# Experts of a fused attention and mixture-of-experts kernel: six row gathers ahead of the first scatter in place of five, and the rows' transpose beside the other transposes, one tile ahead

### Which function is being tuned?

```python
do_compute = x @ w_skip > 0
xc = x[do_compute]
logits = xc @ w_gate
e_idx = np.argmax(logits, axis=1)
for e in range(E):                      # 8 experts, 512 -> 1024 -> 512
    mask = e_idx == e
    h = np.maximum(xc[mask] @ w1[e], 0.0)
    y[mask] = gate_w[mask, None] * (h @ w2[e])
out[do_compute] = xc + y                # the other rows stay x
```

### What was edited?

The gather of tile 5 is issued before the first scatter, and the loop on GpSimd is scatter of n, gather of n + 6. On TensorE `transpose_rows` moves from behind `up` to behind the transposes of `h_sb`, and turns the rows of two tiles further; in the first tile it also runs in its old place. `xT` is then written a tile ahead, so ScalarE must know that `up` has read it: a new semaphore `xT_free` is stepped by the first product of `add_parts`, which stands behind `up` on TensorE's queue. `take(pe, xT_set)` moves with the transpose. On VectorE `rows` stands ahead of `result` in the loop.

```diff
@@ GpSimd
-            for par in (0, 1, 0, 1, 0):
+            for par in (0, 1, 0, 1, 0, 1):
                 gather(par)
-            scatter(0)
-            gather(1)
             pool.wait_ge(counts_done, 1)
             half = half_tiles(pool)
             with pool.Fori(0, half - 2) as i:
-                for par in (1, 0):
+                for par in range(2):
                     scatter(par)
-                    gather(1 - par)
-            for par in (1, 0, 1):
+                    gather(par)
+            for par in (0, 1, 0, 1):
                 scatter(par)
@@ ScalarE
             def copy_rows():
                 take(act, xtr_done)
+                take(act, xT_free)
                 s.activation(xT[:, :], bank[5][:, 0:P], ACT.Copy).then_inc(xT_set, 1)
@@ VectorE
             dve.sem_inc(part_set, 3)
+            dve.sem_inc(xT_free, 1)
...
                     hidden()
+                    rows(par, i + 2)
                     result(par, i)
-                    rows(par, i + 2)
                     keep_rows(2 * i + 4 + par, par)
             for par in range(2):
                 hidden()
+                dve.sem_inc(xs_set, 1)
                 result(par, half - 2)
-                dve.sem_inc(xs_set, 1)
@@ TensorE
-            def add_parts():
+            def add_parts(frees=True):
                 take(pe, part_set)
                 take(pe, y_taken)
                 for c in range(GROUPS):
                     last = mm(...)
+                    if c == 0 and frees:
+                        last.then_inc(xT_free, 1)
                 last.then_inc(sum_done, 1)
 
             def tile(e, before):
-                take(pe, xT_set)
                 up(e)
-                transpose_rows()
+                if before is None:
+                    transpose_rows()
                 add_parts()
...
                 last.then_inc(htr_done, 1)
+                take(pe, xT_set)
+                transpose_rows()
...
             transpose_rows()
-            add_parts()
+            add_parts(False)
+            take(pe, xT_set)
             for e in range(EXP):
...
-            add_parts()
+            add_parts(False)
             take(pe, hT_set)
             for half in range(2):
                 down(EXP - 1, half)
-            add_parts()
+            add_parts(False)
```

More of the change, by code:

```diff
@@ L269, in sparse_attention_moe_kernel @@
     xT_set = sem("xT_set")
+    xT_free = sem("xT_free")
     up_done = sem("up_done")
```

### Where does the old version spend its time?

How to read it: one execution, slowest core, us unless ns; L and a number is a source line. 1 busy time by engine, 2 the same in 40 slices (tenths; PEclk the granted TensorE clock), 3 DMA queues, 4 the chain that set the end, 5 groups by cost and what they waited for, 6 DMA issues and landing times.

```text
span 497.8 us, 10511 instructions
## 1 busy us (share of the span) xinstructions
PE 460.6 (93%) x3901; PEld 344.6 (69%) x3901; DVE 221.8 (45%) x531; ACT 192.5 (39%) x407; POOL 88.0 (18%) x136
## 2 busy tenths in 40 slices
PE   8799997777998979879999999999999999999995
PEld 7678775643444434568888888888888888888884
DVE  5677775622132222435555564443314544333332
ACT  8565653001222212414555545343324434333332
POOL 6856551030434434300000000000000000000000
PEclk9999997799999999989999999999999999999999
DMA  8999985879977089092000000200000002000002
GB/s 225 250 322 326 285 313 188 313 279 393 394 250 281 24 321 375 17 369 95 0 3 0 21 22 0 93 35 0 0 9 33 0 0 84 0 0 0 0 0 84
DMA packets 30626, 67.27 MB, mean 135 GB/s; under 512 B 3400, under 2 KB 9552, under 8 KB 30592
## 3 DMA queue, kind: packets, MB, share of 16 engines
q1 hardware_dynamic: 28960, 64.49, 38.0%
q0 software_dynamic: 1344, 1.76, 1.1%
q10 hardware_dynamic: 288, 0.52, 0.3%
HBM read 60.03 MB, written 7.73 MB: 136 GB/s over the span
## 4 chain that ended last, share of the span: by engine, by line
PE 56%; DMA 1%; DVE 0%; issue 0%; ACT 0%; DVEq 0%; POOLq 0%; SPq 0%
PE bank L1382 9%; PE bank L1384 9%; PE bank L1383 9%; PE bank L1363 9%; PE bank L1361 9%; PE bank L1362 9%; PE bank L1345 1%; DMA xrow<-x_rows 1%; PE bank L1063 1%; DMA x_rows<-y_out,sidx 0%; DVE x_sb L1022 0%; DVE stage L1033 0%; ACT x_sb L710 0%; DVEq L322 0%; POOLq L322 0%
## 5 line engine op out<-in xcount | busy, mean ns | idle before, releaser
L1382 PE MATMUL bank<-w_r,ghi 128*128 128x512 f32 x192 | 76.7, 399 | 0.0
L1383 PE MATMUL bank<-w_r,ghi 128*128 128x512 f32 x192 | 75.9, 395 | 0.0
L1384 PE MATMUL bank<-w_r,glo 128*128 128x512 f32 x192 | 75.9, 395 | 0.0
L1361 PE MATMUL bank<-x_sb,w_r 128*128 (+1 forms) x192 | 75.2, 392 | 0.7 <-DVE x_sb L1022 0.7
L1363 PE MATMUL bank<-x_sb,w_r 128*128 (+1 forms) x192 | 75.8, 395 | 0.0
L1362 PE MATMUL bank<-x_sb,w_r 128*128 (+1 forms) x192 | 75.1, 391 | 0.0
L1042 DVE TENSOR_TENSOR act_g<-act_g,clipped 128x512 f32<-128x512 f32 x48 | 33.3, 693 | 77.3 <-ACT clipped L728 77.3
L727 ACT ACTIVATE act_g<-bank,minus_c 128x512 f32<-128x512 f32 x48 | 33.0, 688 | 87.1 <-DVE clipped L1040 87.1
L1044 DVE TENSOR_TENSOR glo<-act_g,ghi 128x512 fp32r<-128x512 f32 x48 | 33.2, 693 | 34.8 <-ACT ghi L731 34.8
L731 ACT ACTIVATE ghi<-act_g 128x512 fp32r<-128x512 f32 x48 | 30.3, 632 | 37.7 <-DVE act_g L1042 22.8
L1040 DVE TENSOR_SCALAR clipped<-bank 128x512 f32<-128x512 f32 x48 | 33.0, 687 | 26.6 <-PE bank L1363 26.6
(11 more groups left out here) (172 smaller groups left out, 570.2 us busy)
## 6 DMA issues: line engine op xcount, KB each, us to landing
w_f<-w SPq DMA_DIRECT2D x64, 512.0 KB
v_sb<-vW SPq DMA_DIRECT2D x8, 585.0 KB, 6.8
w_f<-w_in SPq DMA_DIRECT2D x8, 512.0 KB, 7.9
w_f<-w_out SPq DMA_DIRECT2D x8, 512.0 KB, 9.3
k_raw<-kT SPq DMA_DIRECT2D x8, 400.0 KB, 6.7
q_sb<-qT SPq DMA_DIRECT2D x16, 192.0 KB, 8.9
x_rows<-x_pair SPq DMA_DIRECT2D x8, 384.0 KB, 5.6
out<-stage SPq DMA_DIRECT2D x12, 256.0 KB, 2.2
```

Of the source, the lines that this page charges most:

```text
L1361: mm(bank[f % 2][:, :], hi, x_hi, start=(c == 0), stop=False)
L1382: mm(bank[4 + i][:, :], hi, w_hi, start=(f == 0), stop=False)
L1383: mm(bank[4 + i][:, :], hi, w_lo, start=False, stop=False)
L1384: last = mm(bank[4 + i][:, :], lo, w_hi, start=False, stop=(f == F2C - 1))
```

### What were the times without the change?

| | |
|---|---|
| median of 3 runs | 497.96 us (495.97 to 499.59) |
| the profiled execution | 499.5 us, span 497.8 us |
| mean granted clock of TensorE | 0.978 |
| busy: TensorE, VectorE, ScalarE, GpSimd | 93%, 45%, 39%, 18% of the span |
| attention and routing | 0 to 107 us |
| experts | 107 to 208 us |
| dense block | 208 to 498 us |

### What was expected?

It took gathers behind scatters to hold the expert tiles at 5.16 us against TensorE's own 4.57. Terms 7.3 - 0.7 + 1.0 - 0 - 0.8 - 0.9 = 5.9 us gained took 497.96 to 492.0, range 488.8 to 496.4.

### What happened to the run time?

Run time went down by 1.0%.

The changed kernel takes 492.9 us in the median of 20 runs, the kernel before 497.06 in 20 runs beside it. The ratio is 0.9898 with a 95% interval of 0.9872 to 0.9924: about 5 us less. (Some executions of either kernel are several us longer than the others, and every ratio here leaves them out, so it can differ from that of the medians.) The forecast was 492.0, faster by over 1% as the likeliest class. The profiled execution took 492.58 us with a span of 490.9.

What follows compares the result with a forecast made beforehand.

Steps and rivals of the forecast that it cites:

- the gather: Expert tiles 2 to 17: one more gather ahead removes TensorE's 5.6 us wait and 1.7 of clock fall, 7.3 us gained.
- the joined transposes: Rows' transpose joined to the `h_sb` pair in each tile: 1.0 us gained, bounds 0 and 2.7.
- the start: Tiles 0 and 1: `up` of tile 1 begins later and the clock may fall, 0.8 us lost, bounds 0.1 and 4.
- the instructions: Straight tiles of experts 3 to 7 wait for fetched code: 0.9 us lost, bounds 0 and 4.1.
- the other 2.2 us of the 9.5: Tiles 2 to 17: part of the 9.5 us above 4.57 a tile, put down to branches and loops, expected to stay.
- The residue: Tiles 2 to 17: one or two late gather chains still miss, 0.7 us lost, bounds 0 and 3.
- `xT_free`: ScalarE's wait to write `xT` until `add_parts` begins: 0, bounds 0 and 0.3 us a tile.
- The end: Last tile and what follows: an extra transpose of stale rows costs 0, and what lies before the last stage stays unchanged.
- Rival B: Gain half lost at the start and to instructions, joined transposes bring nothing: 1.7 us gained, 496.3 us; chance 0.25.
- A: The forecast: the gathers' stalls go and TensorE's 4.57 us a tile is the bound, 490 to 493.9 us; chance 0.58.
- E: The gather isn't what holds TensorE and the stall moves to weights, 497 to 498 us; chance 0.05.
- D: Slower: with rows ahead on VectorE, a late gather holds result, scatter and a later gather, 503 us; chance 0.04.

Runs made afterwards that it cites:

- the repeat: The changed kernel run again, unaltered: 493.25 us, ratio 0.9961 to the kernel before.
- the gathers alone: The kernel before with only GpSimd's order changed, six gathers ahead of the first scatter: 488.34 us, ratio 0.9832 to the kernel before.
- `result` first: The changed kernel with VectorE's order as before, `result` ahead of `rows`: 492.76 us, ratio 0.9958 to the kernel before.
- The late start: The changed kernel with expert 0's tiles keeping the rows' transpose behind `up`, ahead only from tile 1 on: 490.92 us, ratio 0.9929 to the kernel before.
- the transposes alone: The changed kernel with GpSimd's order as before, five gathers ahead: 526.06 us, ratio 1.0604 to the kernel before.
- the code moved: The changed kernel with 48 semaphore steps on TensorE's queue ahead of the first transpose of rows: 496.49 us, ratio 0.9983 to the kernel before.
- thin loads: The changed kernel with loads of expert 7 and the last stage's first half cut to an eighth of their columns, leaving work out: 485.64 us, one execution.
- the warm one: The kernel before with only GpSimd's order changed, plus `keep_busy` 16 in place of 6: 492.41 us, ratio 0.9892 to the kernel before.
- the one moved back: The kernel before with only GpSimd's order changed, plus `keep_busy` 1 in place of 6: 489.54 us, ratio 0.9891 to the kernel before.

### Why was the prediction right, and by which errors?

The time is right because errors of opposite signs nearly cancel, and that is luck. Against the terms of the sum, the gather gave 1.8 us more and the joined transposes 3.6 more. In the first profile the start lost 1.9 more and the instructions 5.8 more, in the repeat 2.7 and 1.9. That makes 3.6 and 6.7 us gained in the experts in place of 5.9; the lengths read from the timelines give 2.3 and 6.0. A sign that the prediction named for being wrong, holes marked "issue" in `down` of experts 3 to 7, came true.

1. **The gather.** Right in mechanism: the idle ahead of the transpose was the gather behind the scatter, and one gather more removes it. The size was 7.3 us and is 9.1 alone (99.7 to 90.6). The step that failed is that the other 2.2 us of the 9.5 "are spread over branches and loops between experts; they stay". They went too. A part had stood in longer rows and not in idle time: `down` of the 16 tiles is 32.4 us long before and 30.8 with the gathers alone. The residue was sized well: the one chain of 150.58 - 140.65 = 9.93 us in the profile after cost TensorE 1.08 us, where I had worked out 1.1 for 9.98.
2. **The joined transposes.** The term is 0.29 us a tile, 4.6 in 16, where I took 1.0 in all and held 2.7 for the most: its bound failed. A third transpose costs the 0.11 I had read (159.92 - 159.44 = 0.48 against 0.37), but what goes is more than the 0.26 of the lone one: `up` hands over to `add_parts` in 1.75 us where it took 1.87 to hand over to the transpose, and the two takes cost nothing. With `result` first a tile takes 4.28 us as well, so the gain isn't VectorE's order. The rule of the Trainium skill (TensorEngine Tiling (Array Packing), Key Properties) that a change of tiling mode drains TensorE, weighed there, pointed the right way.
3. **`xT_free`.** Right, 0: in the profile after, ScalarE's copy to `xT` in the tile shown starts at 157.90, 2.0 us ahead of the next `up` at 159.92, and no quiet tile waits for it.
4. **The start.** The term was +0.8 and is +2.7 in the first profile (15.8 against 13.15) and +3.5 in the second; both inside the bounds of 0.1 and 4. I had both parts, the transpose ahead of `up` and the clock, and took the value near the mild end. The late start shows the first and its clock as 2 to 3 us.
5. **The instructions.** The term was +0.9 and is the largest error. Tile 14 took 3.0 us over 4.3 and tile 17 (188.71 to 198.18) 3.7 more than the 5.75 it takes with the gathers alone, of which 1.4 by the clock that fell behind the hole: 6.7 us, beyond the bound of 4.1. In the repeat it was 0.5 and 2.3. A bound of two waits at 2.05 left out the clock.

6. **The end.** "What lies between the experts and the last stage stays as it is" did not hold in the two profiles of the changed kernel: it was 1.7 us shorter, by the clock (1.00 in place of 0.76).

Rival B named all three places where the gain was given back, the start, its clock and the instructions, and was right in kind. It took the joined transposes to bring nothing, and they brought 4.6. So A came out by B's mechanism. E has nothing for it: no wait for weights is in the profile after. D, slower through the rows ahead of the result, needs a gather that is late; with the sixth gather in flight the longest chain was 9.93. Without it (the transposes alone) D's mechanism cost 29 us against the kernel before.

What stays open: why tile 14 loses 2.7 to 4.2 us in five of the profiles with the moved transposes and the sixth gather, 1.8 in one (the code moved), and 0.5 or nothing in two, thin loads left out. In the profile after, the packet that ends the hole starts 6.5 us behind the first of expert 7's loads, in the repeat 4.2 and with `result` first 7.2, and nothing here says what sets that. Nor is it shown that the gathers alone have no such holes because their tile is longer. 7.0 us from packet to packet and 4.28 against 4.57 us for a tile don't decide it, and the same tile of 4.57 lost time with code at another place (0.88 us in tile 17 of the warm one, 1.1 in tile 14 of the one moved back).

The Trainium skill (Runtime: NRT & Kernel Launch, Instruction fetch mechanics) says that the cost of crossing a block is mostly hidden. Here it is so with little traffic (tiles 12 to 16 with thin loads). Under traffic it holds for the gathers alone in tiles 2 to 16 (DMA share 0.82 in 73.2 us), and not in tiles 14 and 17 of the changed kernel.

### What carries over to other kernels?

Take a combined change apart before it is kept: here one part of the diff gives 1.7% and the whole 1.0% (0.4% in its repeat). When a loop of a few microseconds runs once through long unrolled code beside saturated transfers, count the instruction blocks it needs in that time as one more stream, and read "issue" holes in the middle of a group of matmuls as its sign. Filling a wait with dummy work to hold the clock also moves all the code behind it, and that can cost more than the clock gives.

### What did the hardware show that was not expected?

- Packets of TensorE's instructions at the same place of the code: 7.0 to 9.0 us apart with expert 7's weights moving, 4.7 with these loads cut down. A hole ended 2.4 to 2.7 us behind its packet.
- A wait of 1.9 to 2.4 us was followed by `up` in 3.4 to 3.6 us where another of 2 us (before, 115.9 to 118.4) was not the earlier trace rows; in the former TensorE had waited 2.7 to 3.6 us not long before. Behind the wait of 2.6 to 2.7 us ahead of the dense block the clock was 0.76 in the kernel before and 1.00 after.
- One whole-array transpose between products of 32 columns cost 0.40 us a tile (from the start of `up` to that of `down` 2.37 us with it and 1.97 without), and behind two other such transposes 0.11.
